# Decay matrices of tiles 1 to 3: from an accumulated matmul to rows broadcast through DRAM

## What was changed

Tile 0 (opening) keeps the old way. For tiles 1 to 3 the rows m of all heads are stored to a DRAM tensor m_rows, and read back once per group, broadcast to all 128 partitions, into dx. GpSimd replaces dx by mask - dx, and ScalarE exponentiates each head in place with b, which stands in gt_tok with one value per partition, as its bias. The pairs of matmuls D0 and D1, the products that made decay_rhs on GpSimd and the splits of b and m on VectorE are left out for these tiles. The scores on TensorE wait for the bank that they write instead of for dx. The list of items starts the rows of the next tile at item 2 instead of 5, and spaces them over items 2 to 10. On the DMA queue of SyncE the store and the three broadcasts of a tile stand among the weight loads, each broadcast behind a wait for the product that last read dx.

```diff
@@ -70,7 +70,7 @@
 MLP += [("out2", J2 - 2), ("out2", J2 - 1), ("y", 0)]
 
 
-MARKS = [(0, 0), (5, 0), (34, 22), (35, 23), (37, 24), (38, 25), (57, 37), (58, 37), (68, 38), (69, 40), (71, 40)]
+MARKS = [(0, 0), (2, 0), (10, 6), (14, 7), (34, 22), (35, 23), (37, 24), (38, 25), (57, 37), (58, 37), (68, 38), (69, 40), (71, 40)]
 
 
 def merged():
@@ -165,7 +165,8 @@
         qT = sb("qT", [P, PAIRS, CH])
         kT = sb("kT", [P, PAIRS, CH])
         decay_rhs = sb("decay_rhs", [P, H, CH], F32R)
-        dx = sb("dx", [P, 2, H // 2, CH])
+        m_rows = nc.dram_tensor("m_rows", [G, H, CH], F32, kind="Internal").ap()
+        dx = sb("dx", [P, H, CH])
         pT = sb("pT", [P, H, CH])
         kw = sb("kw", [P, H, HP])
         C = sb("C", [P, H, DA])
@@ -267,6 +268,9 @@
         s_decay_rhs = sem("s_decay_rhs")
         s_D_mm = sem("s_D_mm")
         s_dx = sem("s_dx")
+        s_m_out = sem("s_m_out")
+        s_m_all = sem("s_m_all")
+        s_drop = sem("s_drop")
         s_S_mm = sem("s_S_mm")
         s_pT = sem("s_pT")
         s_inter_mm = sem("s_inter_mm")
@@ -316,7 +320,11 @@
         s_load_win = [sem(f"s_load_win{p}") for p in range(2)]
         s_load_w2 = [sem(f"s_load_w2{p}") for p in range(2)]
         s_group = [sem(f"s_group{g}") for g in range(G)]
-        N_CONST, N_CONST_DVE, GATE_STEPS = 14, 12, 3 * G + 6
+        N_CONST, N_CONST_DVE = 14, 12
+
+        def gate_steps(t):
+
+            return t * (3 * G + 4) + 2 * (t > 0)
 
 
 
@@ -413,11 +421,31 @@
                 sp.wait_ge(s_win_lo, J2 * t + 2 * m + 2)
                 load_win(p, new)
 
+            def store_m(t):
+
+                sp.wait_ge(s_gate_step, gate_steps(t) + 3 * G)
+                if t > 1:
+                    sp.wait_ge(s_m_all, 16 * G * (t - 1))
+                sp.dma_start(m_rows.rearrange("g h t -> h g t"), mrow[:, :].rearrange("h (g t) -> h g t", g=G)).then_inc(s_m_out, 16)
+
+            def spread_m(t, g):
+
+                n = G * t + g
+                if g == 0:
+                    sp.wait_ge(s_m_out, 16 * t)
+                sp.wait_ge(s_pT, BACK + 2 * n)
+                sp.dma_start(dx[:, :, :], m_rows[g:g + 1].rearrange("o h t -> o (h t)").to_broadcast([P, H * CH]).rearrange("p (h t) -> p h t", h=H)).then_inc(s_m_all, 16)
+
             def stream(t):
 
                 for m in range(J2 // 4 - 1):
                     for p in range(2):
-                        load_w2(t, 2 * m + p, p)
+                        if m or p or t:
+                            load_w2(t, 2 * m + p, p)
+                        if not (m or p) and 0 < t < NT - 1:
+                            store_m(t + 1)
+                            for g in range(G):
+                                spread_m(t + 1, g)
                         load_win_behind(t, 2 * m + p, p, 2 * m + p + 2)
                 for p in range(2):
                     load_w2(t, J2 // 2 - 2 + p, p)
@@ -443,7 +471,10 @@
                 load_group(1, g)
             for n in range(EARLY, len(PIECES)):
                 load_piece(n)
-
+                if n == len(PIECES) - 4:
+                    store_m(1)
+                    spread_m(1, 0)
+            spread_m(1, 1)
 
             sp.wait_ge(s_w_hi, len(PIECES))
             sp.wait_ge(s_wgv_lo, 2 * NPC)
@@ -451,6 +482,8 @@
             sp.wait_ge(s_wo_lo, NPC)
             for p in range(2):
                 load_win(p, p)
+            load_w2(0, 0, 0)
+            spread_m(1, 2)
             stream(0)
             store(0)
             for t in range(1, NT - 1):
@@ -498,9 +531,17 @@
                     a.activation(tho[:, :, :], o_in[:, g, :, :], ACT.Tanh, scale=0.5).then_inc(s_tho, 1)
                 elif what in ("D0", "D1"):
                     half = int(what[1])
-                    act.wait_ge(s_D_mm, BACK + 2 * n + half + 1)
-                    act.wait_ge(s_pT, BACK + 2 * n + half - 1)
-                    a.activation(dx[:, half], quad(A[2 * half]), ACT.Exp).then_inc(s_dx, 1)
+                    if opening(t):
+                        act.wait_ge(s_pT, BACK + 2 * n + half - 1)
+                        act.wait_ge(s_D_mm, BACK + 2 * n + half + 1)
+                        a.activation(dx[:, half::2], quad(A[2 * half]), ACT.Exp).then_inc(s_dx, 1)
+                        return
+                    act.wait_ge(s_drop, 2 * (n - G) + half + 1)
+                    for c in range(H // 2):
+                        h = 2 * c + half
+                        b = 2 * G * H + 40 * g + h
+                        last = a.activation(dx[:, h], dx[:, h], ACT.Exp, bias=gt_tok[:, b:b + 1])
+                    last.then_inc(s_dx, 1)
                 elif what == "scale":
                     act.wait_ge(s_xn, BACK + n + 1)
                     a.copy(xn[:, g, DM:DUP], xn[:, g, DM - REM:DM]).then_inc(s_xn_dup, 1)
@@ -623,7 +664,7 @@
             def rows(part, t):
 
 
-                step = GATE_STEPS * t
+                step = gate_steps(t)
                 if part == 0:
 
                     dve.wait_ge(s_fi_in, 16 * (2 * (t + 1)))
@@ -640,6 +681,8 @@
                     at, end, step = slice(c * CH, (c + 1) * CH), (c + 1) * CH - 1, step + 1 + G + 2 * c
                     dve.wait_ge(s_b_row, BACK + t + 1)
                     dve.wait_ge(s_gate_step, step)
+                    if t > 1:
+                        dve.wait_ge(s_m_out, 16 * (t - 1))
                     vec.tensor_tensor_scan(mrow[:, at], gt[0:H, at], gt[0:H, at], initial=vals[:, c:c + 1], op0=ALU.max, op1=ALU.max).then_inc(s_gate_step, 1)
                     dve.wait_ge(s_gate_step, step + 1)
                     after = vals[:, c + 1:c + 2] if c < G - 1 else mlast[:, :]
@@ -650,10 +693,10 @@
                     dve.wait_ge(s_gate_step, step + 3 * G + 2)
                     vec.tensor_tensor(vals_rhs[:, :, :], wide(vals[:, :], H, 2 * G, H), mid(sel[0:H, :], H, 2 * G, H), ALU.mult).then_inc(s_vals_rhs, 1)
                     dve.wait_ge(s_gate_step, step + 3 * G + 3)
-                    vec.tensor_copy(mhi[32:32 + H, :].bitcast(F32R), gt[32:32 + H, :]).then_inc(s_gate_step, 1)
-                    dve.wait_ge(s_D_mm, BACK + 2 * G * t)
-                    vec.tensor_copy(decay_lhs[0:H, :], gt[0:H, :]).then_inc(s_gate_step, 1)
-                else:
+                    if opening(t):
+                        vec.tensor_copy(mhi[32:32 + H, :].bitcast(F32R), gt[32:32 + H, :]).then_inc(s_gate_step, 1)
+                        vec.tensor_copy(decay_lhs[0:H, :], gt[0:H, :]).then_inc(s_gate_step, 1)
+                elif opening(t):
                     dve.wait_ge(s_gate_step, step + 3 * G + 4)
                     vec.tensor_scalar(mstack[64:64 + H, :], mhi[32:32 + H, :], -1.0, None, ALU.mult)
                     vec.tensor_tensor(mstack[96:96 + H, :], mhi[32:32 + H, :], gt[32:32 + H, :], ALU.subtract).then_inc(s_gates_set, 1)
@@ -664,8 +707,9 @@
 
                 dve.wait_ge(s_gates_mm, BACK + t + 1)
                 dve.wait_ge(s_gx, BACK + t)
+                dve.wait_ge(s_dx, 2 * G * t)
                 vec.tensor_copy(gt_tok[:, :], A[2][:, 0:2 * G * H + G * 40]).then_inc(s_gate_step, 1)
-                dve.wait_ge(s_gate_step, GATE_STEPS * (t + 1))
+                dve.wait_ge(s_gate_step, gate_steps(t + 1))
                 ends = gt_tok[:, 0:2 * G * H].rearrange("p (a g h) -> p a g h", a=2, g=G)
                 toks = gt_tok[:, 2 * G * H:].rearrange("p (g r) -> p g r", g=G)
                 vec.tensor_tensor(gexp_in[:, 0], ends[:, 0], toks[:, :, 32:32 + H], ALU.subtract)
@@ -683,7 +727,7 @@
                         dve.wait_ge(s_S_mm, BACK + 2 * n + half + 1)
                         dve.wait_ge(s_dx, 2 * n + half + 1)
                         dve.wait_ge(s_intra_mm, BACK + n)
-                        vec.tensor_tensor(pT[:, half::2, :], quad(A[1 - half]), dx[:, half], ALU.mult).then_inc(s_pT, 1)
+                        vec.tensor_tensor(pT[:, half::2, :], quad(A[1 - half]), dx[:, half::2], ALU.mult).then_inc(s_pT, 1)
                 elif what == "inter":
                     dve.wait_ge(s_inter_mm, BACK + n + 1)
                     dve.wait_ge(s_gx, BACK + t + 1)
@@ -826,12 +870,16 @@
 
             def att(what, g, t):
                 n = G * t + g
-                if what == "gates":
+                if what == "gates" and opening(t):
                     pool.wait_ge(s_gates_set, t + 1)
                     for half in range(2):
                         decay(n, 0, half)
-                elif what in ("D1", "S") and g < G - 1:
+                elif what in ("D1", "S") and g < G - 1 and opening(t):
                     decay(n + 1, g + 1, int(what == "S"))
+                elif what == "qT" and not opening(t):
+                    pool.wait_ge(s_m_all, 16 * (n - G + 1))
+                    for half in range(2):
+                        gp.tensor_tensor(dx[:, half::2], mid(maskF[:, :], P, H // 2, CH), dx[:, half::2], ALU.subtract).then_inc(s_drop, 1)
                 elif what == "kT":
```

(14 more changed lines are left out.)

## The program it belongs to

```python
m_new = np.maximum(f_gate[:, :, t] + m, i_gate[:, :, t])     # for every t of 768
f_stab = np.exp(f_gate[:, :, t] + m - m_new)
i_stab = np.exp(i_gate[:, :, t] - m_new)
C = f_stab[..., None, None] * C + i_stab[..., None, None] * np.einsum('bhd,bhe->bhde', vt, kt)
n = f_stab[:, :, None] * n + i_stab[:, :, None] * kt
h_tilde = np.einsum('bhde,bhe->bhd', C, qt)
y[:, :, t] = sigmoid(o_gate) * h_tilde / np.maximum(np.abs(nq), 1.0)
...
xn = x / rms * rms_g                                          # x: (1536, 320)
x = (silu(xn @ w_gate) * (xn @ w_val)) @ w_out                # 320 -> 1536 -> 320
h = x @ w_in                                                  # 320 -> 2048
out = (np.maximum(h, 0) + alpha * np.minimum(h, 0)) @ w_out2  # -> 320
```

## The kernel as it stood

| what | value |
|---|---|
| median of 3 runs | 501.11 us (499.63 to 501.79) |
| span of the profiled execution | 497.9 us |
| TensorE matmul busy | 480.8 us (97%) |
| TensorE weight load busy | 462.6 us (93%) |
| VectorE busy | 319.8 us (64%) |
| ScalarE busy | 212.6 us (43%) |
| GpSimd busy | 233.0 us (47%) |
| bytes moved | 41.23 MB, mean 83 GB/s |

### Profiler output for the unedited kernel

One profiled execution on the slowest core, in us unless ns is written; L12 is line 12 of the kernel. 1 busy time (PEld: TensorE's weight loads), 2 busy tenths in 40 slices (PEclk: granted clock), 3 DMA queues, 4 the chain that ended last, 5 costly groups with the idle time before them and its releaser, 6 DMA issues.

```text
span 497.9 us, 9124 instructions
## 1 busy us (share of the span) xinstructions
PE 480.8 (97%) x3161; PEld 462.6 (93%) x3161; DVE 319.8 (64%) x643; ACT 212.6 (43%) x508; POOL 233.0 (47%) x250
## 2 busy tenths in 40 slices
PE   5998989999999999999999999999999999999996
PEld 4887888999999999999999999999999999998996
DVE  7586896658887474448878556438879622237663
ACT  1442536346544423236645423234654422245652
POOL 3540758544657225143747324342765522235664
PEclk9999999999999999999999999999999999999999
DMA  7878432124434770002434490002352320004562
GB/s 117 171 134 165 127 95 69 45 63 84 133 84 120 117 114 2 2 0 68 132 95 95 117 163 3 1 2 58 91 124 80 89 67 0 1 0 116 140 128 98
DMA packets 80729, 41.23 MB, mean 83 GB/s; under 512 B 51548, under 2 KB 80684, under 8 KB 80684
## 3 DMA queue, kind: packets, MB, share of 16 engines
q1 hardware_dynamic: 80540, 40.49, 36.7%
q10 hardware_dynamic: 144, 0.16, 0.1%
HBM read 38.67 MB, written 1.97 MB: 82 GB/s over the span
## 4 chain that ended last, share of the span: by engine, by line
PE 81%; DVE 11%; issue 3%; ACT 2%; POOL 1%; ACTq 0%; POOLq 0%; DVEq 0%
PE bank L990 40%; PE bank L1003 16%; PE bank L1006 8%; PE bank L954 4%; PE bank L942 3%; PE bank L918 2%; PE bank L895 2%; PE bank L949 2%; PE bank L960 1%; DVE xn L724 1%; PE bank L932 1%; DVE win L733 1%; PE bank L933 1%; DVE u L763 1%; PE bank L1042 1%
## 5 line engine op out<-in xcount | busy, mean ns | idle before, releaser
L857 POOL TENSOR_TENSOR hidT<-hid,hidT 128x384 fp32r<-128x384 f32 x112 | 118.6, 1059 | 218.2 <-ACT hidT L516 217.5
L516 ACT CAST hidT<-hid 128x384 fp32r<-128x384 f32 x112 | 57.5, 513 | 129.9 <-DVE hid L746 93.7
L990 PE MATMUL bank<-x2T,win 128*128 128x384 f32 x512 | 100.3, 339 | 1.2 <-ACT x2T L561 0.8
L990 PEld LDWEIGHTS bank<-x2T,win 128*128 128x128 f32 x512 | 87.6, 188 | 2.9 <-DVE win L733 1.3
L740 DVE SCALAR_TENSOR_TENSOR u<-th,bank 128x384 f32<-128x384 f32 x48 | 26.6, 554 | 90.7 <-ACT th L541 90.6
L990 PE MATMUL bank<-xT,wg 128*128 128x384 f32 x384 | 75.2, 338 | 1.8 <-DVE u L740 1.8
L990 PE MATMUL bank<-xT,wv 128*128 128x384 f32 x384 | 76.1, 341 | 0.0
L990 PEld LDWEIGHTS bank<-xT,wg 128*128 128x128 f32 x384 | 65.9, 188 | 3.0 <-issue 2.0
L990 PEld LDWEIGHTS bank<-xT,wv 128*128 128x128 f32 x384 | 66.3, 188 | 1.2 <-DVE hid L746 0.3
L1003 PE MATMUL bank<-w,hidT 128*128 128x320 f32 x360 | 63.3, 311 | 0.6 <-POOL w L849 0.6
L763 DVE TENSOR_SCALAR u<-bank,alpha_sb 128x384 f32<-128x384 f32 x64 | 39.4, 616 | 32.9 <-PE bank L990 32.7
(11 more groups left out here) (133 smaller groups left out, 646.8 us busy)
## 6 DMA issues: line engine op xcount, KB each, us to landing
shared<-in_moe_w_out SPq DMA_DIRECT2D x38, 320.0 KB, 5.3
shared<-in_moe_w_in SPq DMA_DIRECT2D x34, 256.0 KB
shared<-in_moe_w_in SPq DMA_DIRECT2D x34, 128.0 KB
q_in<-in_q SPq DMA_DIRECT2D x12, 160.0 KB, 4.2
k_in<-in_k SPq DMA_DIRECT2D x12, 160.0 KB, 4.7
v_in<-in_v SPq DMA_DIRECT2D x12, 160.0 KB, 4.5
o_in<-in_o_gate SPq DMA_DIRECT2D x12, 160.0 KB, 4.3
shared<-in_moe_w_gate SPq DMA_DIRECT2D x6, 256.0 KB
```

The lines of the kernel that those rows point to most:

```text
L516: a.copy(hidT[:, i % NH, 0], hid[:, i % 2]).then_inc(s_hid_hi, 1)
L857: gp.tensor_tensor(hidT[:, i % NH, 1], hid[:, i % 2], hidT[:, i % NH, 0].bitcast(F32), ALU.subtract).then_inc(s_hid_lo, 1)
L990: last = te.matmul(dst, w[:, blk, col:col + P], x[:, part, xb, :], start=(n == 0), stop=(n == len(terms) - 1))
```

## Measured

The kernel now needs 0.66% less time.

The changed kernel takes 497.34 us (median of 4 runs, 497.07 to 497.57), beside 501.44 us for the kernel before (by now the median of 4 runs): a ratio of 0.9934 with a 95% interval of 0.9915 to 0.9953. By the medians it is faster by 4.1 us. By the ratio, which is not the quotient of these two medians, it is faster by 3.3 us, with an interval of 2.4 to 4.3 us. That is about half of what was forecast. The two profiled executions differ by less, 497.9 - 495.5 = 2.4 us. The executions of the kernel before lie in two groups (of 17 taken for the experiments, eight took 499.45 to 500.18 us and nine 500.86 to 501.85 us), and what sets them apart was not found.

What follows compares the result with a forecast made beforehand. The prediction took TensorE to bound the kernel where the change acts. From 501.1 us it took 8.3 us for 18 matmul pairs and added 0.7 us for short waits: 493.5 us, range 491.0 to 498.0.

Steps and rivals of the forecast that it cites:

- TensorE bounds the kernel, and a pair costs 0.46 us: TensorE, busy 104.64 of 105 us, sets the span; leaving out 18 decay matmul pairs at 0.46 us saves 8.3 us.
- GpSimd swaps a product for a subtraction of the same shape, so nothing net: On GpSimd in the decay groups: the mask subtraction replaces a product of the same shape, adding no net work.
- The allowance of 0.7 us for short waits: Term added to the forecast time: 0.7 us for short waits behind the longer work of ScalarE.
- 11 us were estimated: On ScalarE: four 128x128 exponentials at 0.3 us each replace one of 593 ns, some 11 us more over the kernel.
- It ends slower if the broadcasts land late: GpSimd and ScalarE hold up hidden activations; 1.5 us stalls in nine groups give 506.3 us; chance of over 0.5% slower 0.06.
- 6 to 8 us estimated: Landing time of each 512 KB broadcast, estimated from 320 KB of weights in 5.3 us; 11 us of room claimed.

## Review

### Why the change brought half of what was predicted

The kernel went from 501.44 to 497.34 us (0.9934, 0.9915 to 0.9953); 493.5 us was predicted, with a range of 491.0 to 498.0 us. The time lies inside the range, near its slow end. The direction was right, and so was the reason for it. The size was wrong: 7.6 us was forecast, and the medians differ by 4.1 us, the ratio by 3.3 us.

- **The main cause.** Leaving 18 pairs of 128x512 matmuls out of TensorE's order saves about 8 us, and 3 x (1.58 + 0.31) = 5.7 us of it comes back as waits of TensorE for GpSimd. In each of tiles 1 to 3 the mask subtraction of group 2 takes 2.84 us on GpSimd, directly ahead of the split that makes the low part of the output weights, which TensorE needs next. 7.8 us less busy time less 5.7 us of waits gives 2.1 us; the two traces differ by 2.4 us. Shown by moving this subtraction alone to a place where GpSimd was idle: these waits went, and the kernel took 493.61 us, 0.9879 of the kernel before (0.9847 to 0.9911). That is 3.7 us less, not 5.7 us: in its trace the granted clock was 0.93 between 35 and 60 us, which put the work behind it back by 1.7 us, and shorter waits came up. That this kernel lands 0.1 us from the predicted 493.5 us is in part luck.
- **TensorE bounds the kernel, and a pair costs 0.46 us:** right, within some tenths of a microsecond per tile. One tile, from the transposes of x2 to those of the next, took 115.87 us before, 115.02 us after, and 113.37 us with the subtraction moved: 2.50 us less than before, where six pairs less the change in the waits give 2.69 us. With the pairs alone left out of the kernel before, the tile took 113.90 us and the whole kernel 494.77 us (0.9893, 0.986 to 0.9926). In the tile ahead of it the same sum is 0.3 to 0.5 us too high.
- **"GpSimd swaps a product for a subtraction of the same shape, so nothing net":** this is the step that failed. It weighed the busy time, which grew by 5.7 us (233.0 to 238.7 us; a subtraction took 1392 ns where a product had taken 1102 ns), and not the place. The old products for group 2 ran in the gated layer, 2.04 us in one block from 218.64 us, with idle time of GpSimd behind them; the new subtraction stands ahead of group 2's query transposes, which the order of the items puts at the start of the leaky layer. There GpSimd makes the low parts of hidT and of the output weights in turn, and had about 1.1 us to spare: before, the split was done at 235.94 + 0.87 = 236.81 us, and TensorE's use of it began at 237.90 us in its timeline. 2.8 us of new work against 1.1 us of slack leaves 1.7 us, and 1.6 us was measured.
- **The allowance of 0.7 us for short waits** was looked for behind ScalarE. It was GpSimd that needed 5.7 us. ScalarE's work did grow (212.6 to 225.3 us, 11 us were estimated), and took no part: with short exponentials in place of the long ones it was busy for 214.0 us, and the kernel still took 498.6 us.
- **"It ends slower if the broadcasts land late":** they do not. They land in 3.7 us at the median and 5.3 us at most (6.0 us with the subtraction moved), with 6 to 8 us estimated. Only the very first one holds GpSimd up, for 3.2 us, and no wait of TensorE is marked there. With every broadcast cut from 512 KB to 4 KB the kernel took 497.25 us, the same time. The mechanism named there, an engine that works in order holding up the hidden activations queued behind a decay step, is close to the one that struck: what was held up was the split of the output weights, and the source was not a late broadcast but GpSimd's own 2.84 us, in three of nine groups.
- **What stays open.** The wait for the copies of x2 is 0.16 us in some tiles and 0.85 us in others: 0.85 us in three tiles of the kernel without the pairs, in one with short exponentials, in two with the broadcasts cut to 4 KB. It costs 0.7 us where it comes up; which neighbour tips it was not tried. With the subtraction moved, the first such wait is 1.37 us, and there ScalarE had waited 1.96 us for the first load of output weights. The earlier place of the next tile's rows in the list, the splits taken off VectorE and the other wait of the scores came with the change and were not tried alone; what of the unexplained tenths per tile is theirs is not known.

### What to carry to other kernels

When work is moved off the engine that bounds, ask of each step on the new engine not only whether there is time for it, but what stands right behind it in that engine's order and how soon the bound engine needs that. An engine that is busy for 48% of the span had a slack of 1.1 us at the one place where 2.8 us were put, and 6.3 us of idle time a few items earlier. When a saving arrives in part, take one period of the steady part of the trace, count every wait in it before and after, those that went away too, and see whether saving less waits meets the measured period: here it did within 0.2 us in one tile and within 0.5 us in the one ahead of it.

### What the runs showed of the hardware

- Four narrow exponentials with a per-partition bias cost twice one wide one. 128x128 with a bias took 388 ns (median of 72), and four in a row 1.28 us, where 128x512 without one took 626 ns. How much of this is the bias, no run here separates. The Trainium skill ("ScalarE: Activation LUTs", section "What ACT_TABLE_LOAD costs") gives 280 ns + 0.833 ns per element with a bias from a pointer operand, and 186 ns + 0.833 ns per element with immediates. From this I estimate 387 and 613 ns; the traces agree within about 2%.
- The subtraction on GpSimd took 1287 to 1622 ns for one shape in the kernel after. In the timeline of the kernel after a VectorE split with two inputs in SBUF, which takes 549 ns at the median, took 1.26 us when it fell on the subtraction of group 2:

```profile
233.60 1.26 DVE L777 TENSOR_TENSOR win<-shared,win 128x384 fp32r<-128x384 f32 x1 [0.20 <-ACT win L565]
```

  The Trainium skill ("SBUF — State Buffer", section "Who interferes with whom") states that a VectorE instruction with two SBUF inputs contends with a GpSimd instruction that reads SBUF; these durations agree with it. The lost time does not need it: moved to the idle place, the two subtractions still took 2.76 us, and the waits were gone. Two of the shortest, 2 x 1.29 = 2.6 us by my estimate, would still outlast the 1.1 us of slack.
- Reading 4 KB of DRAM into all 128 partitions, 512 KB written in all, landed in 3.4 to 5.3 us (median 3.7 us) in the kernel after, sooner than 320 KB of weights did (5.1 us at the median).
